# A fused attention and two-mixture kernel: softmax maxima per batch, three swapped weight slots, closed weight rows, and slice moves issued by ScalarE

**Profiler page.** How to read it: one execution, slowest core, us unless ns; L and a number is a source line. 1 busy time by engine, 2 the same in 40 slices (tenths; PEclk the granted TensorE clock), 3 DMA queues, 4 the chain that set the end, 5 groups by cost and what they waited for, 6 DMA issues and landing times.

```text
span 1101.0 us, 19053 instructions
## 1 busy us (share of the span) xinstructions
PE 1086.3 (99%) x7865; PEld 889.1 (81%) x7865; DVE 481.5 (44%) x939; ACT 312.0 (28%) x669; POOL 8.4 (1%) x20
## 2 busy tenths in 40 slices
PE   8999999899999999999999999999999999999998
PEld 8999964577688888888888888888888888888886
DVE  6898852235553433334334333442343324433332
ACT  5566531222122333223212222222132212222210
POOL 1000000000000000000000000000000000000000
PEclk9999999999999999999999999999999999999999
DMA  7676349948531010011001100110011001000111
GB/s 258 225 267 228 112 159 359 384 165 249 158 96 39 20 49 10 1 29 39 11 1 29 49 1 3 34 43 1 1 39 39 1 1 40 18 1 32 45 48 48
DMA packets 39957, 91.65 MB, mean 83 GB/s; under 512 B 5184, under 2 KB 5440, under 8 KB 39872
## 3 DMA queue, kind: packets, MB, share of 16 engines
q1 hardware_dynamic: 39872, 90.42, 24.7%
HBM read 82.02 MB, written 4.72 MB: 79 GB/s over the span
## 4 chain that ended last, share of the span: by engine, by line
PE 96%; DMA 2%; ACT 1%; DVE 1%; issue 0%; SPq 0%; POOL 0%; POOLq 0%; ACTq 0%
PE ps L1111 24%; PE ps L1110 24%; PE ps L1109 24%; PE pj L1091 6%; PE pj L795 4%; PE ps L826 4%; PE ps L857 3%; PE ps L972 1%; PE ps L1044 1%; DMA wslot<-in_moe_w_dram 1%; PE ps L810 1%; PE ps L1004 1%; PE pj L910 1%; DMA w1late<-in_moe_w_dram 1%; PE pj L780 1%; PE ps L780 1%
## 5 line engine op out<-in xcount | busy, mean ns | idle before, releaser
L1111 PE MATMUL ps<-w2hl,hsp 128*128 128x512 f32 x1152 | 452.1, 392 | 0.0
L1110 PE MATMUL ps<-w2hl,hsp 128*128 128x512 f32 x1152 | 450.6, 391 | 0.0
L1109 PE MATMUL ps<-w2hl,hsp 128*128 128x512 f32 x1152 | 449.2, 390 | 0.1
L715 DVE SCALAR_TENSOR_TENSOR hsp<-pj,hsp 128x384 fp32r<-128x384 f32 x382 | 191.0, 552 | 523.1 <-ACT hsp L465 523.1
L465 ACT ACTIVATE hsp<-pj 128x384 fp32r<-128x384 f32 x382 | 162.3, 492 | 650.5 <-PE pj L1091 650.5
L1111 PEld LDWEIGHTS ps<-w2hl,hsp 128*128 128x128 f32 x1152 | 216.2, 188 | 45.9
L1109 PEld LDWEIGHTS ps<-w2hl,hsp 128*128 128x128 f32 x1152 | 216.4, 188 | 43.6 <-issue 1.3
L1110 PEld LDWEIGHTS ps<-w2hl,hsp 128*128 128x128 f32 x1152 | 216.2, 188 | 42.0
L723 DVE SCALAR_TENSOR_TENSOR acc<-ps,p_cur,acc 128x512 f32<-128x512 f32 x126 | 93.6, 743 | 12.8 <-PE ps L1111 12.8
L1091 PE MATMUL pj<-ct,a_cur 128*128 128x384 f32 x288 | 68.2, 338 | 0.0
L1091 PEld LDWEIGHTS pj<-ct,a_cur 128*128 128x128 f32 x288 | 53.2, 187 | 9.4
(11 more groups left out here) (153 smaller groups left out, 512.0 us busy)
## 6 DMA issues: line engine op xcount, KB each, us to landing
wslot<-in_moe_w_dram SPq DMA_DIRECT2D x68, 512.0 KB, 7.0
w1late<-in_moe_w_dram SPq DMA_DIRECT2D x56, 256.0 KB, 5.4
w2raw<-in_moe_w_dram SPq DMA_DIRECT2D x56, 256.0 KB, 2.6
vb<-in_v_dram SPq DMA_DIRECT2D x8, 650.0 KB, 4.0
qT<-in_q_dram SPq DMA_DIRECT2D x8, 576.0 KB, 3.8
out_dram<-acc SPq DMA_DIRECT2D x16, 256.0 KB, 2.0
kT<-in_k_dram SPq DMA_DIRECT2D x7, 576.0 KB, 6.1
a_all<-ast SPq DMA_DIRECT2D x28, 128.0 KB, 2.3
```

What stands on the lines that cost most here:

```text
L715: V.scalar_tensor_tensor(out=hsp[par][:, 1, ft, :], in0=hidden_bank(n, ft)[:, :CH], scalar=0.0, in1=hsp[par][:, 0, ft, :].bitcast(FP32), o ...
L1109: M(ps[4 + tt][:, :], hi, w[:, 0, ft, :], start=(ft == 0), stop=False)
L1110: M(ps[4 + tt][:, :], hi, w[:, 1, ft, :], start=False, stop=False)
L1111: ins = M(ps[4 + tt][:, :], lo, w[:, 0, ft, :], start=False, stop=(ft == FT - 1))
```

**Starting point.**

| what | value |
|---|---|
| time, median of 3 (lowest to highest) | 1102.98 us (1102.78 to 1103.21) |
| profiled execution: its own time, its span | 1102.92 us, 1101.0 us |
| TensorE busy | 1086.3 us (99%) |
| VectorE busy | 481.5 us (44%) |
| ScalarE busy | 312.0 us (28%) |
| granted TensorE clock | 1.00 |
| chain that ended last | PE 96%, DMA 2%, ACT 1%, DVE 1% |

**Reference program.**

```python
# linear attention, 4 batches, 8 heads, 576 tokens, head size 64
proj = q_or_k @ w_phi
proj = proj - max(abs(proj))
phi = concat([exp(proj), exp(-proj)])
x = (phi_q @ (phi_k.T @ v)) / (phi_q @ sum(phi_k) + 1e-6)   # -> (2304, 512)
# first mixture: 8 experts of 4 slots, F = 1024
logits = x @ phi                              # (2304, 32)
d = exp(logits - logits.max(0)); d /= d.sum(0) + 1e-9
slot_input = d.T @ x                          # (32, 512)
slot_out[e] = relu(slot_input[e] @ w1[e]) @ w2[e]
c = exp(logits - logits.max(1)); c /= c.sum(1) + 1e-9
x = c @ slot_out                              # (2304, 512)
# second mixture: 8 dense experts
P = exp(x @ w_gate - max)
repeat 8 times: P /= P.sum(1) + 1e-9; P /= P.sum(0) + 1e-9; P *= N / E
out = sum over e of P[:, e] * (relu(x @ w1[e]) @ w2[e])
```

**Change tried.**

- Softmax over tokens: VectorE takes a maximum for each of the four batches straight from PSUM, ScalarE exponentiates the slot-major logits with it, TensorE transposes the exponentials; a factor per batch, exp of its maximum less the common one, scales the partial sums and the slot inputs afterwards. The logits themselves are copied and transposed for the other softmax (c) behind that.
- Three buffers (hs1, hT0, hT1) go to the first three weight slots; their old place under x_sb becomes three slots for chunks 39 to 41, loaded after the slot inputs are done (spart_ready).
- Both second-layer weights are laid out on the host so that a row of a chunk is one run of 4 KB, not two of 2 KB.
- The moves of expert slices (move_a) are issued by ScalarE, not SyncE, behind each second rounding.
- The gate's maximum and normalisations start one step later; the keep_warm counts between second-layer chunks go from 8, 26, 34 to 0, 4, 4, and others change.

The diff, cut to its core:

```diff
 SINK = 8
-SINK_AT = 3
+SINK_AT = 4
 GATE_COL = 480
...
 NSLOT = len(SLOT_ORDER)
+SWAPPED = 3
 BEFORE_LATE = 2 * CHUNKS + KT
...
         return BASE_SLOTS + n - 2 * CHUNKS, 2
+    if NSLOT <= n < NSLOT + SWAPPED:
+        return n, 1
     return SLOT_ORDER[n % NSLOT], n // NSLOT + 1
...
     (lg, ex_l, l_tok, d_tok), R1 = run(C3 - N * 4, [
-        ("lg", [P, S + LEFT], FP32), ("ex_l", [P, S], FP32), ("l_tok", [P, NT, NS], FP32), ("d_tok", [P, NT, NS], FP32)])
+        ("lg", [P, S + LEFT], FP32), ("ex_l", [P, S + LEFT], FP32), ("l_tok", [P, NT, NS], FP32), ("d_tok", [P, NT, NS], FP32)])
     SL0 = (nc.sbuf_usable_end - base - BASE_SLOTS * SLOT) // 32 * 32
...
     wslot = [at(f"wslot{i}", [P, F], SL0 + SLOT * i if i < BASE_SLOTS else XT0 + SLOT * (i - BASE_SLOTS) if i < BELOW
-                else SL0 - SLOT if i == BELOW else C3 - N * 4 - 2 * D * 4)
-             for i in range(NSLOT)]
+                else SL0 - SLOT if i == BELOW else C3 - N * 4 - 2 * D * 4 if i < NSLOT else X0 + P * 4 + D * 4 + F * 4 + SLOT * (i - NSLOT))
+             for i in range(NSLOT + SWAPPED)]
+    hs1, hT0, hT1 = [at(name, shape, SL0 + SLOT * SLOT_ORDER[i])
+                     for i, (name, shape) in enumerate((("hs1", [P, F]), ("hT0", [P, FT, P]), ("hT1", [P, FT, P])))]
     w2hl = [at(f"w2hl{i}", [P, 2, FT, D], SL0 + i * 2 * FT * D * 4, FP32R) for i in range(2)]
...
-    (spart, sinT, hs0, hs1, hT0, hT1, so0, so1, cT4, csp, aq), R2 = run(X0, [
-        ("spart", [P, D], FP32), ("sinT", [P, KT, NS], FP32), ("hs0", [P, F], FP32), ("hs1", [P, F], FP32),
-        ("hT0", [P, FT, P], FP32), ("hT1", [P, FT, P], FP32), ("so0", [P, D], FP32), ("so1", [P, D], FP32),
+    (spart, sinT, hs0, _), R2 = run(X0, [
+        ("spart", [P, D], FP32), ("sinT", [P, KT, NS], FP32), ("hs0", [P, F], FP32), ("hs1_was", [P, SWAPPED * F], FP32)])
+    (so0, so1, cT4, csp, aq), R2 = run(R2, [
+        ("so0", [P, D], FP32), ("so1", [P, D], FP32),
         ("cT4", [P, 5, P], FP32), ("csp", [P, NT, 4, NS], FP32), ("aq", [P, F // 4], FP32)])
...
             s, _ = slot_of(n)
-            if n >= NSLOT:
+            if s >= NSLOT:
+                eng.wait_ge(spart_ready, 1)
+            elif n >= NSLOT:
...
             elif n < 2 * CHUNKS:
-                eng.dma_start(wslot[s][:, :].rearrange("p (i d) -> p i d", i=2), w2_c[4 * hf + g, r]).then_inc(slot_loaded[s], 16)
+                eng.dma_start(wslot[s][:, :], moe_w2[4 * hf + g, r]).then_inc(slot_loaded[s], 16)
             else:
...
                     for w in range(2):
-                        sp.dma_start(w2raw[:, w, :], w2b_c[1, w]).then_inc(w2_loaded[w], 16)
-                if p >= 2:
-                    done = LATE_PASSES[1 if p == 2 else 3][1]
-                    sp.wait_ge(a_hi, 6 if p == 2 else 8)
-                    sp.wait_ge(a_lo, 6 if p == 2 else 8)
-                    for g, e in enumerate(done):
-                        move_a(sp, g, e)
+                        sp.dma_start(w2raw[:, w, :], moe2_w2[1, w // 2][:, D * (w % 2):D * (w % 2) + D]).then_inc(w2_loaded[w], 16)
             load_w2(1, range(2, FT))
...
-            act.wait_ge(lgp_ready, 2)
+            act.wait_ge(cmax_found, 1)
+            A(ex_l[:, :S // 2], ps[4][:, :S // 2], ACT.Exp, bias=sm[:, 1:2], accum_out=sm[:, 2:3]).then_inc(d_exp, 1)
+            A(ex_l[:, S // 2:S], ps[5][:, :S // 2], ACT.Exp, bias=sm[:, 1:2], accum_out=sm[:, 3:4])
+            A(ex_l[:, S:S + LEFT], ps[5][:, S // 2 - LEFT:S // 2], ACT.Exp, bias=sm[:, 1:2]).then_inc(d_exp, 1)
+            A(lg[:, :S // 2], ps[4][:, :S // 2], ACT.Copy)
             A(lg[:, S // 2:S], ps[5][:, :S // 2], ACT.Copy)
...
-            act.wait_ge(d_shift, 1)
-            A(d_tok[:, :, :], d_tok[:, :, :], ACT.Exp).then_inc(d_exp, 1)
+            act.wait_ge(cmax_spread, 1)
             act.wait_ge(cmax_stored, 1)
-            A(ex_l[:, :], lg[:, :S], ACT.Exp, bias=sm[:, 1:2], accum_out=sm[:, 2:3]).then_inc(d_exp, 1)
+            A(sm[:, 24:25], ps[1][:, 0:1], ACT.Exp, bias=sm[:, 0:1]).then_inc(group_scaled, 1)
+            act.wait_ge(spart_ready, 1)
+            act.wait_ge(dsum_inverted, 1)
+            A(spart[:, :], ps[2][:, :], ACT.Copy, scale=sm[:, 27:28]).then_inc(spart_stored, 1)
             act.wait_ge(ltok_shift, 1)
             A(c_tok[:, :, :], l_tok[:, :, :], ACT.Exp).then_inc(c_exp, 1)
-            act.wait_ge(spart_ready, 1)
-            act.wait_ge(dsum_inverted, 1)
-            A(spart[:, :], ps[2][:, :], ACT.Copy, scale=sm[:, 3:4]).then_inc(spart_stored, 1)
             for hf in range(2):
...
                             a_rounded(p % 2)
+                            if p % 2 == 1:
+                                act.wait_ge(a_lo, 5 + p)
+                                for g, done in enumerate(LATE_PASSES[p][1]):
+                                    move_a(act, g, done)
                         if first and j >= NC:
...
             dve.wait_ge(lgp_ready, 1)
-            V.tensor_copy(lg[:, :S // 2], ps[4][:, :S // 2]).then_inc(lg_dve, 1)
-            dve.wait_ge(lg_dve, 1)
-            dve.wait_ge(lg_act, 1)
-            V.reduce_max(sm[:, 0:1], lg[:, :S], AX.X).then_inc(cmax_found, 1)
+            V.reduce_max(sm[:, 25:26], ps[4][:, :S // 2], AX.X)
+            dve.wait_ge(lgp_ready, 2)
+            link(V.reduce_max(sm[:, 26:27], ps[5][:, :S // 2], AX.X))
+            V.tensor_scalar(sm[:, 1:2], sm[:, 25:26], sm[:, 26:27], -1.0, ALU.max, ALU.mult).then_inc(cmax_found, 1)
+            V.tensor_tensor(sm[:, 0:1], sm[:, 25:26], sm[:, 26:27], ALU.max).then_inc(cmax_stored, 1)
+            def full_tiles(dst, src):
+                return V.tensor_copy(dst[:, 0:BT * B, :].rearrange("p (g j) s -> p j g s", g=B), src[:, :].rearrange("p (j g s) -> p j g s", j=BT, g=B))
+            def left_tiles(dst, src):
+                for half in range(2):
+                    rows = slice(64 * half, 64 * half + 64)
+                    ins = V.tensor_copy(dst[rows, BT * B:NT, :], src[rows, :P].rearrange("p (a h s) -> p a h s", a=2, h=2)[:, :, half, :])
+                return ins
+            dve.wait_ge(dtok_ready, 1)
+            full_tiles(d_tok, ps[6]).then_inc(d_stored, 1)
             dve.wait_ge(cmax_row, 1)
-            V.tensor_reduce(out=sm[0:1, 48:48 + NS], in_=ps[4][0:1, 0:P].rearrange("p (g s) -> p s g", g=4), axis=AX.X, op=ALU.max).then_inc(cmax_all, 1)
+            V.tensor_reduce(out=sm[0:1, 48:48 + NS], in_=ps[0][0:1, 0:P].rearrange("p (g s) -> p s g", g=4), axis=AX.X, op=ALU.max).then_inc(cmax_all, 1)
             dve.wait_ge(cmax_all, 1)
...
                             -1.0, None, ALU.mult).then_inc(cmax_negated, 1)
-            def by_token(dst, src):
-                V.tensor_copy(dst[:, 0:BT * B, :].rearrange("p (g j) s -> p j g s", g=B), src[0][:, :].rearrange("p (j g s) -> p j g s", j=BT, g=B))
-                for half in range(2):
-                    rows = slice(64 * half, 64 * half + 64)
-                    ins = V.tensor_copy(dst[rows, BT * B:NT, :], src[1][rows, :P].rearrange("p (a h s) -> p a h s", a=2, h=2)[:, :, half, :])
-                return ins
+            left_tiles(d_tok, ps[7]).then_inc(d_stored, 1)
+            dve.wait_ge(d_exp, 2)
+            dve.wait_ge(group_scaled, 1)
+            V.scalar_tensor_tensor(out=sm[:, 28:29], in0=sm[:, 2:3], scalar=sm[:, 3:4], in1=sm[:, 24:25], op0=ALU.add, op1=ALU.mult).then_inc(group_summed, 1)
+            dve.wait_ge(dsum_ready, 1)
+            link(V.tensor_scalar(sm[:, 29:30], ps[1][:, 8:9], 1e-9, None, ALU.add))
+            link(V.reciprocal(sm[:, 29:30], sm[:, 29:30]))
+            V.tensor_tensor(sm[:, 27:28], sm[:, 29:30], sm[:, 24:25], ALU.mult).then_inc(dsum_inverted, 1)
+            dve.wait_ge(sin_ready, 1)
+            V.tensor_copy(sinT[:, :, :], ps[3][:, :P].rearrange("p (k s) -> p k s", k=KT)).then_inc(sin_stored, 1)
             dve.wait_ge(ltok_ready, 1)
-            link(by_token(l_tok, ps[6:8]))
-            dve.wait_ge(cmax_spread, 2)
-            V.tensor_tensor(d_tok[:, :, :], l_tok[:, :, :], ps[5][:, NS:2 * NS].unsqueeze(1).broadcast_to([P, NT, NS]), ALU.subtract).then_inc(d_shift, 1)
-            V.tensor_copy(sm[:, 1:2], ps[5][:, 0:1]).then_inc(cmax_stored, 1)
-            dve.wait_ge(d_shift, 1)
+            full_tiles(l_tok, ps[6])
+            link(left_tiles(l_tok, ps[7]))
             link(V.reduce_max(small18[:, 0, :], l_tok[:, :, :], AX.X))
             V.tensor_tensor(l_tok[:, :, :], l_tok[:, :, :], small18[:, 0, :].unsqueeze(2).broadcast_to([P, NT, NS]), ALU.subtract).then_inc(ltok_shift, 1)
-            dve.wait_ge(dsum_ready, 1)
-            link(V.tensor_scalar(sm[:, 3:4], ps[4][:, 0:1], 1e-9, None, ALU.add))
-            V.reciprocal(sm[:, 3:4], sm[:, 3:4]).then_inc(dsum_inverted, 1)
-            dve.wait_ge(sin_ready, 1)
-            V.tensor_copy(sinT[:, :, :], ps[3][:, :P].rearrange("p (k s) -> p k s", k=KT)).then_inc(sin_stored, 1)
             dve.wait_ge(c_exp, 1)
...
                         if opening:
```

(70 more changed lines are left out.)

**Effect.** New time over old: 1.0097, so slower.

The changed kernel took 1113.80 us (median of 4, 1112.97 to 1114.32), the kernel before 1103.03 us: ratio 1.0097, 95% interval 1.008 to 1.0115. It is about 10.8 us slower, outside the predicted range.

What follows compares the result with a forecast made beforehand. TensorE was taken to bound the kernel, early savings reaching the end unchanged. Gain 7.4 us, stalls 4.7 and 4 us, 0.5 us returned: about +0.9 us; stalls taken slightly smaller, 1102.5 us, range 1095 to 1105.5.

Steps and rivals of the forecast that it cites:

- a gain of 7.4 us: Before the last four second-layer chunks: their last chunk lands near 200 us instead of 204 us and sets TensorE's pace.
- stalls of 4.7 and 4 us: TensorE waits for VectorE's normalisation behind ScalarE's issuing: about 4.7 us for 16 slices, about 4 us for the 12 later.
- 0.5 us back: On SyncE: removing the expert-slice moves from its queue returns 0.5 us.
- the cost of the moves: Expert slices issued by ScalarE hold its evictions and delay VectorE's normalisation; TensorE stalls about 4.7 and 4 us.
- The hole in the loads: Weight loads near 169 us wait for slots in use; three extra slots close the hole, about 2 us.
- the longer rows: Second-layer weight loads after the logits: 4 KB rows, seen at 405 GB/s against 387, give about 1.9 us.
- the landing of the last second-layer weight chunk: Before TensorE's last four second-layer chunks: landing moves from near 204 us to near 200 us, then sets the pace.
- the forecast 3.9 us: Weight loads before the last second-layer chunk: about 2 us from the closed hole and about 1.9 us from longer rows.
- the softmax chain: Between the logits and the first expert layer: the shorter chain starts that layer about 2 us earlier.
- the step that cut 60 warming transposes: TensorE between second-layer chunks: 6.8 us saved at 0.114 us each; with the softmax, last chunks near 199 instead of 207.75 us.
- Its end of the issuing: ScalarE's first 16 slices: issuing waits for the subtraction at 268.92 us and holds its evictions until about 279 us.
- The forecast's strongest way to the other side: ScalarE issues a slice in about 0.33 us, stalls shrink to about 1 us, kernel takes 1096 us, clearly faster.

**Why the prediction was wrong.**

The main cause of the 10.8 us is that the transfers which move the expert slices are issued by ScalarE and no longer by SyncE. With these moves put back on SyncE the changed kernel was faster than the original (ratio 0.9965); with the moves alone given to ScalarE the original was slower by 1.4% (1.0136). While ScalarE issues 16 and then 12 slices, for 11.28 and 8.01 us, it evicts nothing; VectorE stands behind its evictions, and TensorE behind VectorE's column sums, idle for 6.41 and 5.37 us.

The forecast added up a gain of 7.4 us, stalls of 4.7 and 4 us, and 0.5 us back: about +0.9 us (+0.8 by these figures), and with the stalls taken as slightly smaller a time of 1102.5 us. Counted the same way, the trace comes to +12.2 us. The step that failed is the cost of the moves: the half clock behind the stalls was put at nothing and took about 5.3 us; the stalls were 3.1 us too small and the gain 2.9 us too large.

- **The shortened stages, forecast at 7.4 us, gave 4.5 us.** The direction was right and the size was not. The hole in the loads closed, and with the longer rows the rate went from 387 to about 408 GB/s, as forecast; and as forecast the landing of the last second-layer weight chunk set the pace. But the forecast had put that landing near 204 us in the kernel before, and there the chunk was issued at 195.4 us and landed at 206.8 us. So, although the loads gained more than the forecast 3.9 us (about 5.0 us; in the changed kernel the chunk was there at 201.1 us, and its token transposes had begun 0.69 us earlier), TensorE could start on the last four chunks only 5.75 us earlier. That the softmax chain gave 1.1 us, not 2 (24.49 to 23.38 us from the first token transpose to the first expert layer), did not bind: TensorE waited for the chunk. And the step that cut 60 warming transposes left out that they had kept the clock up: TensorE now idled for 2.17 us ahead of the last four chunks, its granted clock fell to 0.50, and the last 16 instructions took 3.57 us instead of 1.92. With the idle filled they took 1.92 us again. On longer rows the Trainium skill (Perfetto Trace Analysis, DMA Optimizations) says that small transfers carry overhead and batching them into larger ones, such as 4 KB instead of 2 KB, raises throughput; the trace agrees, by about 5%.
- **That ScalarE's issuing would stall TensorE by way of the column sums was right, and it was sized too small.** The forecast took SyncE's 10.13 us for the first 16 issues and worked out stalls of 4.7 and 4 us; it then counted them as slightly smaller, with no row for that. Measured were 11.28 us of issuing and stalls of 6.41 and 5.37 us. Its end of the issuing, 279 us, also fits issues that start with VectorE's subtraction at 268.92 us; behind the end of the subtraction, SyncE's own had ended at 279.82 us. That ScalarE is the slower issuer is not shown: the same 16 slices took 10.13 and 10.99 us on SyncE (before, and with the moves put back) and 10.69 and 11.28 us on ScalarE (with the moves alone, and in the changed kernel). The forecast's strongest way to the other side, that ScalarE issues a slice in 0.33 us as SyncE's quickest weight load took, was wrong: a slice took 0.61 us on ScalarE in the median, and 0.59 us on SyncE before.
- **Half of the chain was missing: the clock.** Behind each of the two idles TensorE ran at 1.2 GHz for some 5 to 6 us, and the sum had no term for it. Twelve instructions took 3.64 us instead of 1.92. Worked out from such pairs, the two stretches cost about 5.3 us, nearly half of what the waiting itself cost. With transposes filling both waits the clock stayed at 2.4 GHz and the ratio fell from 1.0097 to 1.0056, 4.5 us, though the column sums were no earlier. The Trainium skill (TensorE: Matmul & The Clock Gate, Part 1) has the low level as the default that activity lifts; the trace agrees, with 0.50 granted behind each idle and 1.00 again while TensorE worked on.
- **The sum.** Counted from the column sums of token step 5, the changed kernel lost 16.65 us: 6.41 and 5.37 of idle, about 5.3 of half clock, less 0.53 for a wait for late weights that the moves had caused on SyncE. With 4.46 us gained before, the trace comes out 12.2 us behind from the first token transpose on; the attention ended 0.69 us earlier there, so the span is 11.5 us longer, and the medians of the clocked times put the loss at 10.8 us.

That the length of the issuing sets the stall was tried as well: with half of the slices issued by ScalarE and half by SyncE the idles fell to 2.81 and 2.39 us and the ratio to 1.0046. Not tried was a place for the issues where ScalarE has slack, a few in each step.

**What to carry to other kernels.**

While ScalarE issued its 16 transfers, for 11.28 us, it did nothing else, though its busy share was only 28% before. When issues move to an engine that computes, multiply their number by the length of one from the trace, with some room (16 took between 10.13 and 11.28 us here), and look at what stands behind that engine in the same step. If a stall on TensorE comes out, add the stretch at half clock behind it, read from pairs of the same instruction at either level. And before warming work is cut, ask whether the wait that it filled goes too; if only the work goes, the next real instructions pay.

**What was not expected of the hardware.**

- Two engines that issued slices at once slowed each other. Sixteen slices took ScalarE 11.28 us when it issued them all; shared between ScalarE and SyncE, eight each, they took 7.69 and 8.62 us. But six weight loads that SyncE issued from 266.8 us on, in the midst of ScalarE's 16 slices, left the seven slices beside them at 0.61 us in the median, so it is not any issue beside them that slows them; what does is open. The Trainium skill (Perfetto Trace Analysis, DMA Instruction — HWDGE) says that the sequencer locks a shared descriptor generator for exclusive use; the longer issues agree, the slices beside the weight loads show no such wait, and no run here shows the lock itself.
- A slice of 32 rows of 4 KB between places on chip took 0.61 us to issue in the median; in the kernel before, the 32 chunks of 128 such rows that were loaded first took 0.34 us, and four that were loaded while the transfers were dense 0.59 us. Fewer rows were not cheaper; whether the kind of transfer or the load on the engines makes the difference stays open.
